# One score product with 256 moving columns in place of two with 128, and its low half added afterwards

**Profiler page.** How to read it: one execution, slowest core, us unless ns; L and a number is a source line. 1 busy time by engine, 2 the same in 40 slices (tenths; PEclk the granted TensorE clock), 3 DMA queues, 4 the chain that set the end, 5 groups by cost and what they waited for, 6 DMA issues and landing times.

```text
span 1129.0 us, 18280 instructions
## 1 busy us (share of the span) xinstructions
PE 1110.6 (98%) x6167; PEld 1016.7 (90%) x6167; DVE 858.5 (76%) x1192; ACT 597.7 (53%) x1266; POOL 600.3 (53%) x489
## 2 busy tenths in 40 slices
PE   8899999999999999999999999999999999999998
PEld 7799999999999999999999998888888888888886
DVE  7788587787787787885875526569877888897688
ACT  6686576575675665674753325424434344245330
POOL 5696566675675676775755424236423354334232
PEclk9899999999999999999999999999999999999999
DMA  9342244443543554532426027666687656667445
GB/s 271 129 149 63 89 169 155 162 160 127 177 167 128 199 160 150 189 130 89 152 82 251 2 78 267 192 199 191 192 280 258 199 188 196 195 215 245 156 155 181
DMA packets 84875, 190.06 MB, mean 168 GB/s; under 512 B 5952, under 2 KB 11072, under 8 KB 84800
## 3 DMA queue, kind: packets, MB, share of 16 engines
q1 hardware_dynamic: 67648, 151.29, 41.1%
q10 hardware_dynamic: 17152, 37.75, 9.7%
HBM read 147.07 MB, written 41.94 MB: 167 GB/s over the span
## 4 chain that ended last, share of the span: by engine, by line
PE 88%; DVE 5%; ACT 3%; issue 2%; DMA 1%; DVEq 0%; SPq 0%; ACTq 0%
PE p_y L1293 7%; PE p_h L1271 7%; PE p_y L1294 7%; PE p_y L1295 7%; PE p_h L1272 7%; PE p_h L1273 7%; PE p_y L1303 6%; PE p_y L1304 6%; PE p_y L1305 6%; PE p_pair L1303 3%; PE p_h L1303 3%; PE p_pair L1304 3%; PE p_h L1304 3%; PE p_pair L1305 3%; PE p_h L1305 3%
## 5 line engine op out<-in xcount | busy, mean ns | idle before, releaser
L580 POOL TENSOR_TENSOR gs_lo<-hidden,gs_hi 128x1024 fp32r<-128x1024 f32 x60 | 154.5, 2579 | 273.8 <-ACT gs_hi L796 273.8
L497 POOL TENSOR_TENSOR g_lo<-g_raw,g_hi 128x384 fp32r<-128x384 f32 x112 | 120.5, 1076 | 176.4 <-ACT g_hi L670 176.4
L1293 PE MATMUL p_y<-g_hi,w_hi 128*128 128x384 f32 x512 | 176.9, 346 | 0.9 <-DVE g_lo L931 0.8
L1271 PE MATMUL p_h<-x_hi,w_hi 128*128 128x384 f32 x504 | 173.4, 344 | 0.0
L1294 PE MATMUL p_y<-g_lo,w_hi 128*128 128x384 f32 x512 | 172.1, 336 | 0.0
L1295 PE MATMUL p_y<-g_hi,w_lo 128*128 128x384 f32 x512 | 172.0, 336 | 0.0
L1272 PE MATMUL p_h<-x_lo,w_hi 128*128 128x384 f32 x504 | 168.9, 335 | 0.0
L1273 PE MATMUL p_h<-x_hi,w_lo 128*128 128x384 f32 x504 | 168.9, 335 | 0.0
L670 ACT ACTIVATE g_hi<-g_raw 128x384 fp32r<-128x384 f32 x128 | 67.3, 526 | 177.5 <-DVE g_raw L926 173.8
L791 ACT ACTIVATE hidden<-hidden 128x1024 f32<-128x1024 f32 x48 | 50.9, 1061 | 153.0 <-DVE hidden L1024 153.0
L1303 PE MATMUL p_y<-gs_hi,down_ring 128*128 128x512 f32 x336 | 130.9, 390 | 0.6 <-DVE bottom L1064 0.6
(11 more groups left out here) (159 smaller groups left out, 2656.8 us busy)
## 6 DMA issues: line engine op xcount, KB each, us to landing
up_ring<-pairs SPq DMA_DIRECT2D x84, 512.0 KB, 4.3
down_ring<-pairs SPq DMA_DIRECT2D x84, 512.0 KB, 4.3
pairs<-pair_split ACTq DMA_DIRECT2D x16, 1024.0 KB, 5.0
qkv_raw<-qkv SPq DMA_DIRECT2D x28, 576.0 KB, 3.7
qkv_other<-qkv SPq DMA_DIRECT2D x28, 576.0 KB, 3.7
pairs<-pair_split ACTq DMA_DIRECT2D x16, 768.0 KB, 3.7
w_ring<-weights SPq DMA_DIRECT2D x16, 512.0 KB, 5.4
w_raw<-halves ACTq DMA_DIRECT2D x16, 512.0 KB, 5.8
```

The lines of the kernel that those rows point to most:

```text
L497: pool.tensor_tensor(g_lo[:, f % GRING, :], g_raw[:, f % 2, :], g_hi[:, f % GRING, :], ALU.subtract).then_inc(g_lo_done, 1)
L580: pool.tensor_tensor(gs_lo[:, j], source, gs_hi[:, j], ALU.subtract).then_inc(gs_lo_pool, 1)
L1271: pe.matmul(o, w_hi[:, f, cols], x_hi[:, c, :], start=(c == 0), stop=False)
L1293: pe.matmul(o, w_hi[:, f, cols], g_hi[:, s, :], start=(f == 0), stop=False)
```

**Timings so far.**

| | before |
|---|---|
| median of 3 runs (lowest to highest) | 1130.12 us (1129.44 to 1130.18) |
| the profiled execution: its time, its span | 1130.68 us, 1129.0 us |
| TensorE busy | 1110.6 us (98%) |
| VectorE busy | 858.5 us (76%) |
| ScalarE busy | 597.7 us (53%) |
| GpSimd busy | 600.3 us (53%) |
| mean granted TensorE clock | 0.996 of full speed |
| score matmuls (two lines of 224 each) | first at 39.7 us, last at 581.2 us |
| TensorE's share of the chain that ended last | 88% |

**Reference program.**

```python
def _attn_ref(q, k, v, mem_k, mem_v):              # q, k, v: (4, 8, 768, 64)
    chunk, left_ctx, right_ctx = 32, 16, 8
    ...
    for c in range(nc):
        ...
        k_full = np.concatenate([mem_k, k_ctx], axis=2)
        v_full = np.concatenate([mem_v, v_ctx], axis=2)
        scores = scale * np.matmul(q_c, k_full.transpose(0, 1, 3, 2))
        scores = scores - np.max(scores, axis=-1, keepdims=True)
        a = np.exp(scores)
        a = a / (np.sum(a, axis=-1, keepdims=True) + 1e-09)
        out[:, :, c_start:c_end] = np.matmul(a, v_full)
...
x = attention output as (3072, 512)
h = x @ moe_w_in;  g = max(h, 0) + alpha * min(h, 0);  x = g @ moe_w_out
h = x @ moe2_w_in; g = h * sigmoid(1.702 * h);         out = g @ moe2_w_out
```

**Modification.** A head's k is kept with its high and low parts in one buffer (`qk_split`), and one matmul per window takes both as 256 moving columns. The high and the low products land side by side, windows 0 and 1 in the first bank of `p_pair`, windows 2 and 3 in the second. VectorE masks the high halves, one bank at a time (`mask_merged`), while ScalarE copies the low halves of the other bank (`copy_low`); GpSimd then adds the low rows (`add_low`), and VectorE takes the maximum (`shift_merged`). On VectorE the mask now stands ahead of the step's `leaky`; the turn moves from the third to the fourth chunk of its step and waits for the next head's mask and low copies. The scores of the first tile come one step later.

```diff
+FIRST_SCORES = [s + 1 for s in SCORES_AT]
...
-        qk_hi = at("qk_hi", place["qkv_raw"], [P, 2, VO], F32R)
-        k_lo = at("k_lo", place["qk_hi"], [P, 2, NW * WK], F32R)
-        v_split = at("v_split", place["k_lo"], [P, VRING, NW, 2, D], F32R)
+        qk_split = at("qk_split", place["qkv_raw"], [P, 2, VO + NW * WK], F32R)
+        v_split = at("v_split", place["qk_split"], [P, VRING, NW, 2, D], F32R)
...
+        low_rows = at("low_rows", place["row_inv"], [WQ, NW, WK])
...
+        scores_of = p_pair[0:WQ, :].rearrange("p (b w a k) -> p b w a k", b=2, w=HALF, a=2)
...
+        def heads_at(step, lag, first):
+
+            return [h for h, s in enumerate(FIRST_SCORES if first else SCORES_AT) if s + lag == step]
...
+            def add_low(g):
+                pool.wait_ge(low_copied, g - HEADS + 1)
+                pool.wait_ge(masked, g + 1)
+                pool.tensor_tensor(scores[:, :, :], scores[:, :, :], low_rows[:, :, :], ALU.add).then_inc(low_added, 1)
...
+                    if attention:
+                        for h in heads_at(k, 1, first):
+                            add_low(HEADS * t + HEADS + h)
...
                     if pending is not None and not first:
                         split_g(FB * t + pending, pending)
...
+            def copy_low(g):
+                act.wait_ge(score_ready, g + 1)
+                act.wait_ge(low_added, g - HEADS)
+                act.activation(low_rows[:, HALF:NW, :], scores_of[:, 1, :, 1, :], ACT.Copy,
+                               scale=SCALE).then_inc(half_copied, 1)
+                act.wait_ge(half_masked, g - HEADS + 1)
+                act.activation(low_rows[:, 0:HALF, :], scores_of[:, 0, :, 1, :], ACT.Copy,
+                               scale=SCALE).then_inc(low_copied, 1)
...
                     if attention:
-                        for h in after(k, TURN_LAG):
+                        for h in heads_at(k, 0, first):
+                            copy_low(g0 + h)
+                        for h in heads_at(k, TURN_LAG, first):
                             split_turned(g0 + h)
-                        for h in exps_at(k, first):
+                        for h in heads_at(k, 1, first):
                             exponentials(g0 + h, probs, scores)
-                        for h in after(k, VALUE_LAG):
+                        for h in heads_at(k, VALUE_LAG, first):
                             copy_parts(g0 + h, h, t)
                     for b in range(FB):
...
+            def mask_merged(g, part):
+                dve.wait_ge(score_ready, g + 1)
+                dve.wait_ge(exp_done, g)
+                dve.scalar_tensor_tensor(out=scores[:, 0:HALF, :], in0=scores_of[:, 0, :, 0, :], scalar=SCALE,
+                                         in1=mask[:, bass.ds(part, HALF), :], op0=ALU.mult,
+                                         op1=ALU.add).then_inc(half_masked, 1)
+                dve.wait_ge(half_copied, g - HEADS + 1)
+                dve.scalar_tensor_tensor(out=scores[:, HALF:NW, :], in0=scores_of[:, 1, :, 0, :], scalar=SCALE,
+                                         in1=mask[:, bass.ds(part + HALF, HALF), :], op0=ALU.mult,
+                                         op1=ALU.add).then_inc(masked, 1)
+
+            def shift_merged(g):
+                dve.wait_ge(low_added, g - HEADS + 1)
+                dve.tensor_reduce(row_shift[:, 0, :], scores[:, :, :], AX.X, ALU.max, negate=True).then_inc(shifted, 1)
...
+                        for h in heads_at(k, 2, first):
                             normalise(g0 + h, probs)
-                        for h in after(k, TURN_LAG):
+                        for h in heads_at(k, 0, first):
+                            mask_merged(g0 + h, (t + 1) % TPB)
+                        for h in heads_at(k, TURN_LAG, first):
                             split_turned(g0 + h)
                     if kind == "up":
                         leaky(FB * t + f, f, first)
...
                     if attention:
-                        for h in first_mask(k) if first else after(k, 0):
-                            mask_scores(g0 + h, (t + 1) % TPB, scores, p_score)
+                        for h in heads_at(k, 0, first):
+                            shift_merged(g0 + h)
...
                 for w in range(NW):
-                    q = qk_hi[:, h % 2, QO + w * WQ:QO + (w + 1) * WQ]
-                    o = p_score[0:WQ, w * WK:(w + 1) * WK]
-                    pe.matmul(o, q, qk_hi[:, h % 2, KO + w * WK:KO + (w + 1) * WK], start=True, stop=False)
-                    last = pe.matmul(o, q, k_lo[:, h % 2, w * WK:(w + 1) * WK], start=False, stop=True)
+                    k_both = qk_split[:, h % 2, KO:].rearrange("p (a n) -> p a n", a=2)[:, :, w * WK:(w + 1) * WK]
+                    last = pe.matmul(scores_of[:, w // HALF, w % HALF], qk_split[:, h % 2, QO + w * WQ:QO + (w + 1) * WQ],
+                                     k_both, start=True, stop=True)
                 last.then_inc(score_ready, 1)
...
-            def turn(g):
+            def turn(g, h):
                 pe.wait_ge(probs_ready, g + 1)
+                more = 2 if h < HEADS - 1 else 1
+                pe.wait_ge(masked, g + more)
+                pe.wait_ge(low_copied, g - HEADS + more)
...
-                    for g in turns if c == KC // 2 else ():
-                        turn(g)
+                    for g, h in turns if c == KC - 1 else ():
+                        turn(g, h)
                     for g, h in heads if c == KC - 1 else ():
                         values(g, h)
...
-                        for h in first_scores(k) if first else after(k, 0):
+                        for h in heads_at(k, 0, first):
                             score(g0 + h, h)
```

More of the change, by code:

```diff
@@ L237, in build @@
         score_ready, masked, shifted = sem("score_ready"), sem("masked"), sem("shifted")
+        half_copied, half_masked = sem("half_copied"), sem("half_masked")
+        low_copied, low_added = sem("low_copied"), sem("low_added")
         exp_done, sum_guarded, inverted, probs_ready = (
@@ L480, in add_parts @@
                 pool.tensor_tensor(x, x, x_parts[:, 2, :], ALU.add).then_inc(head_taken, 2)
+            def add_low(g):
+                pool.wait_ge(low_copied, g - HEADS + 1)
+                pool.wait_ge(masked, g + 1)
+                pool.tensor_tensor(scores[:, :, :], scores[:, :, :], low_rows[:, :, :], ALU.add).then_inc(low_added, 1)
             def split_kv(g, h, raw):
                 pool.wait_ge(qkv_hi_done, g + 1)
-                pool.tensor_tensor(k_lo[:, h % 2, :], raw[:, KO:VO], qk_hi[:, h % 2, KO:VO], ALU.subtract)
+                pool.tensor_tensor(qk_split[:, h % 2, VO:], raw[:, KO:VO], qk_split[:, h % 2, KO:VO], ALU.subtract)
                 pool.tensor_tensor(v_split[:, h % VRING, :, 1, :], raw[:, VO:QKV].rearrange("p (w d) -> p w d", w=NW),
@@ L554, in tile @@
                     if attention:
-                        for h in after(k, VALUE_LAG + 1):
+                        for h in heads_at(k, VALUE_LAG + 1, first):
                             if h % 2:
@@ L610, in split_group @@
                     act.wait_ge(head_ready, g - VRING + 1)
-                act.activation(qk_hi[:, h % 2, :], raw[:, 0:VO], ACT.Copy)
+                act.activation(qk_split[:, h % 2, 0:VO], raw[:, 0:VO], ACT.Copy)
                 act.activation(v_split[:, h % VRING, :, 0, :], raw[:, VO:QKV].rearrange("p (w d) -> p w d", w=NW),
@@ L876, in split_q @@
                 up = slice(D, P)
-                dve.tensor_tensor(qk_hi[up, h % 2, QO:KO], raw[up, QO:KO], qk_hi[up, h % 2, QO:KO],
+                dve.tensor_tensor(qk_split[up, h % 2, QO:KO], raw[up, QO:KO], qk_split[up, h % 2, QO:KO],
                                   ALU.subtract).then_inc(q_lo_done, 1)
@@ L978, in tile @@
                     if attention:
-                        for h in after(k, 2):
+                        for h in heads_at(k, 2, first):
                             normalise(g0 + h, probs)
-                        for h in after(k, TURN_LAG):
+                        for h in heads_at(k, 0, first):
+                            mask_merged(g0 + h, (t + 1) % TPB)
+                        for h in heads_at(k, TURN_LAG, first):
                             split_turned(g0 + h)
@@ L1367, in tile @@
                 for k, (kind, f) in enumerate(FIRST_STEPS if first else STEPS):
-                    turns = [g0 + h for h in after(k, TURN_LAG)] if attention else []
-                    heads = [(g0 + h, h) for h in after(k, VALUE_LAG)] if attention else []
+                    turns = [(g0 + h, h) for h in heads_at(k, TURN_LAG, first)] if attention else []
+                    heads = [(g0 + h, h) for h in heads_at(k, VALUE_LAG, first)] if attention else []
                     if kind == "up":
```

**Predicted.** The prediction took TensorE to bound the kernel where the heads run, its matmuls following without a gap. It summed 1130 - 11 (shorter score matmuls) + 25 (gate delay) + 8 (addition and moved turn) = 1152 us, range 1120 to 1172 us.

**Outcome.** The edit cost 12.4% of the run time.

The changed kernel takes 1269.89 us, the median of four runs (1263.25 to 1276.76), beside 1129.78 us for the kernel before: a ratio of 1.124, with a 95% interval of 1.1218 to 1.1263. It is 12.4% slower, and 1269.89 us lies far above the predicted range of 1120 to 1172 us.

The account below looks back on a forecast made before the run.

Parts of the forecast that it names:

- TensorE saves 0.2 us a head, 11 us: Score matmuls on TensorE: four of 256 columns replace eight of 128, 0.72 us becoming 0.52 us per head, 56 heads.
- the mask ahead of the gate delays ScalarE's queue: 28 heads after an up step: gate ends 1.4 us later, TensorE waits about 0.9 us each at the values product, 25 us.
- In the other 28 heads the maximum waits for GpSimd's addition: Heads without a gate in between: the addition and the moved turn delay the turned probabilities, 0.3 us each, 8 us, guessed.
- A wait costs TensorE its length: Unstated assumption at TensorE's waits: they were added to the time at their length, 25 us and 8 us.
- The way to the other side: Rival: slack from waits or room in ScalarE's queue keeps values ready, about 1121 us; chance 0.21 for faster by over 0.2%.

**Why the prediction was wrong.**

The forecast, 1152 us, had the direction right and the size wrong: the loss was 140.1 us in place of 22. The main cause is the addition of the low scores on GpSimd. Without it (the low scores computed and copied, not added) the kernel took 1166.35 us in place of 1269.89: 103.5 of the 140.1 us. With the same addition on VectorE it took 1182.52 us, so 87 us are due to the engine it was put on: GpSimd does its work in program order, and the addition stood behind the gate's low part (1.37 us), the sums of two heads' products (1.0 us each) or, in the first tile, the splitting of weights (2.79 us). VectorE, next in the chain, waited for it in every head, 115.9 us in all, with the low part of the turned probabilities stuck behind; the exponentials on ScalarE waited with it. TensorE then waited 73.8 us for the values product's operand. In the seven tiles with heads its idle time grew by 101.5 us, and its busy time by 35.8 us, at granted clocks of 0.89 to 1.00 in place of 0.97 to 1.00.

Point by point:

- *TensorE saves 0.2 us a head, 11 us.* Right within the reading. From the start of a head's score product to the start of the matmul behind it took 0.65 us before (478.10 to 478.75) and takes 0.47 us now, four matmuls 0.12 us apart, as these rows show, two of the kernel before and two of the changed one (start us, us, engine, line, tiles, forms, count):

```profile
478.10 0.22 PE L1211 MATMUL p_pair<-qk_hi 128*96 128x128 f32 x1
...
478.75 0.39 PE L1293 MATMUL p_y<-g_hi,w_hi 128*128 128x384 f32 x1
...
589.83 0.64 PE L1242 MATMUL p_pair<-qk_split 128*96 128x256 f32 x4
590.30 0.34 PE L1327 MATMUL p_y<-g_hi,w_hi 128*128 128x384 f32 x1
```

  That is 0.18 us a head, 10 us in all.

- *Where the score follows an up step, the mask ahead of the gate delays ScalarE's queue, and TensorE waits 0.9 us in each of 28 heads, 25 us.* The size of a wait was right: 0.68 to 0.87 us in the last tile with heads, though in three heads of it and not in four. It was not the main term, and its sum was about half of the forecast's. With the addition left out, moving the mask back behind the gate gave 13.7 us (1166.35 to 1152.67), and the values product's waits, 15.9 us in 21, were gone; with the addition in place the same move gave nothing (1276.12 us), since it made masks and low copies later for the addition.

- *In the other 28 heads the maximum waits for GpSimd's addition, and the moved turn delays the probabilities: 0.3 us each, 8 us, a guess.* This step failed. In the last tile with heads these waits were 0.80, 1.83, 1.79 and 2.06 us; in the first tile single ones reached 5.9 us. The 0.3 us held no duration for the addition, which takes 1.28 us, and nothing for the work ahead of it on GpSimd; nor did the forecast see that the low part of the turned probabilities stands behind the maximum on VectorE. The tasks ahead of the addition, and their durations, could have been read from GpSimd's timeline of the kernel before and from the program.

- *A wait costs TensorE its length.* This was silently assumed, and it was not always so. After a wait of 1.83 us eleven matmuls ran about 0.32 us apart, at a granted clock of 0.50 (1.2 GHz), before the distance went back to 0.17 us. In one tile that held 10.4 us of idle time, the busy time grew by 5.7 us in spite of the shorter score product. In the second tile, with 13.9 us of idle time and single waits of up to 2.06 us, the granted clock stayed at 1.00. The Trainium skill, in TensorE: Matmul & The Clock Gate, Part 1, says that an idle array falls to half its clock, 1.2 GHz of 2.4; the granted clock here shows these two levels.

- *The first tile was not priced by itself.* It lost 34.65 us, about twice what a later one did. Without the addition it lost 2.2 us (123.90 beside 121.70 us), so nearly all of this is the addition too, which there stood behind the splitting of weights on GpSimd.

- *The way to the other side, that waits give slack to the next head, did not come about.* Each head's chain from score to normalised probabilities runs through the same queues, so that a late head can make its successor late; this is argued from the program, not tried alone. When the maximum was moved behind the low part of the turned probabilities, the values product's waits fell to 15.1 us, but the next score product waited 58.0 us for copies that stood behind the late exponentials on ScalarE, and the kernel took 1248.16 us. When the addition was moved up in GpSimd's program, 47.5 us came back, not 103.5, for it still added to the chain and GpSimd idled for the low copies.

Of the 36.6 us left without the addition, 13.7 us are the mask's place ahead of the gate. The remaining 22.9 us, and the 10 us saved on TensorE that they swallow, were not separated by a run, and their cause stays open. The trace shows where they are: with the addition left out and the mask behind the gate, the second to fourth pass of ScalarE's loop took 86.47, 85.47 and 85.42 us in place of 79.40, 79.75 and 79.45, 18.8 us of the loss, while the four other tiles with heads lost 2.9 us together. Early in each of these three ScalarE stands still for 3.6 us, told below, and TensorE then waits 3.2 us for a gate's low part. Over all tiles the turn waits 17.9 us for masks and low copies; the turn's later place was not tried by itself.

**What to carry to other kernels.**

An engine with 53% busy time is not free at the moment at which work arrives: before handing it a link of a chain that others wait for, read what stands ahead of that link in its program and add the rest of that work to its latency. A wait on an in-order engine is paid by all that stands behind it, so moving the waiting instruction can move the wait to another queue (58.7 us less at the values product, 58.0 us more at the score product); shorten the chain or put the link on the engine that consumes it, even if that is the busier one (an addition of 689 ns on VectorE cost 16 us, one of 1279 ns on GpSimd 103.5 us). And where TensorE runs without a gap, look at its granted clock behind the waits before pricing them: here 101.5 us more of idle time came with 35.8 us more of busy time, unevenly over the tiles.

**What the runs showed of the hardware.**

The same addition, 96 x 512 fp32 in on-chip memory, takes a median of 1279 ns on GpSimd and 689 ns on VectorE, a factor of 1.86. The Trainium skill, in GPSIMD Engine Reference, 4.1 Engine selection, gives about twice the time for operations with two inputs; the trace agrees. What it cost the kernel, 87 us, was far more than that difference, 0.59 us in each of 56 heads or 33 us.

Not expected was a stall at the start of ScalarE's loop body. In the changed kernel ScalarE stands still twice, with no wait that the profile shows, after the copies of a tile's result, which begin at 449.52 (timeline of ScalarE, columns as above):

```profile
454.69 0.94 ACT L683 ACTIVATE g_hi<-g_raw 128x384 fp32r<-128x384 f32 x2 [3.53 <-issue]
...
459.22 0.38 ACT L663 ACTIVATE low_rows<-p_pair 96x256 f32<-96x256 f32 x1 [3.59 <-issue]
```

The first of the two stalls comes in the second to fourth pass of ScalarE's loop, and in these TensorE then waited for a gate's low part, 8.7 us in all. The kernel before has none at that place. One queue of instruction packets also grew (its line on the page: packets, MB, share):

```profile
q14 instruction: 42, 0.34, 0.1%
```

It was 25 packets before, and is 41 to 43 in every kernel of this study that has the two more copies per head in ScalarE's loop. That the loop's longer body has to be fetched again in each pass would fit both, but it was not tried, and no run shows it.
